# Output adds ahead of low parts, last slopes on VectorE, two Strassen products between the last down products

## The chip, the cores and the metric

The kernel runs on one core of a Trainium2 chip. TensorE (PE) multiplies matrices into PSUM, 8 banks of 128 x 512 float32; VectorE (DVE), ScalarE (ACT) and GpSimd (POOL) do the elementwise work; SyncE (SP) issues the DMAs between device memory and SBUF. Each engine runs its own list of instructions in order, and engines wait for one another by semaphores. The metric is the device time of one execution in microseconds, the median of several.

## The reference

```python
def _attn_ref(q, k, v):                       # q, k, v: 2 x 8 heads x 576 x 64
    scores = scale * np.matmul(q, k.transpose(0, 1, 3, 2))
    kth = np.partition(scores, -32, axis=-1)[..., -32:-31]
    scores = np.where(scores >= kth, scores, -1e9)
    attn = np.exp(scores - np.max(scores, axis=-1, keepdims=True))
    return np.matmul(attn / (np.sum(attn, axis=-1, keepdims=True) + 1e-09), v)

def _moe_ref(x, w_in, w_out, alpha):          # x: 1152 x 512, d_ff 2048
    h = x @ w_in
    return (np.maximum(h, 0.0) + alpha * np.minimum(h, 0.0)) @ w_out

def _moe2_ref(x, w_a, w_b, w_out):            # d_ff 1536
    return ((x @ w_a) * (x @ w_b)) @ w_out

# attention, heads side by side -> _moe_ref -> _moe2_ref
```

All of it is float32.

## The kernel before

The 1152 tokens are nine tiles of 128. **Attention** goes over 36 head pairs; for each row VectorE finds the 32 largest scores by four rounds of MAX8 and MATCH_REPLACE8. **The first FFN** runs beside it, some steps behind: a tile's attention output is transposed (`turn_x`), multiplied by a quarter of w_in (`up`), sloped, transposed (`turn_g`) and multiplied by a quarter of w_out (`down`, in two halves of six matmuls) into one bank. Such a quarter is a sequence, 0 to 35; four make a tile. At the end of the ranking the sequences 30 to 35 are still to be finished. In matmuls that must be exact, a float32 operand is split into a high part (`hi_of_...`, a rounding copy on ScalarE) and a low part (`lo_of_...`, the difference, on VectorE or GpSimd), and three products hi x hi, hi x lo, lo x hi are summed.

**The slope** of a sequence in bank U: before, ScalarE's `halves_of_h` takes the two Relu halves for sequences up to `LAST_UP` = 31 and GpSimd's `slope_and_sum` multiplies by alpha and subtracts; from 32 on VectorE's `slope_and_sum` does it in two instructions from the bank. Whoever has read the bank last raises `u_free`, for which the next user of the bank (`up`, `turn_x`) waits, and `turn_g` too where VectorE did the slope.

**The second FFN** computes the two products with w_a and w_b as a 2 x 2 Strassen product: seven products a unit, numbered 1 to 7, run in the order of `M_ORDER`, with 7 sums of y (first FFN's output, transposed) and 7 of q (the weights), each split into high and low parts. A unit is (f, cb): one of 12 column blocks f of 128 and one of two token blocks (cb 0: four tiles, cb 1: five). Units run in the order of `UNITS`: (0,0), (1,0), (2,0), (0,1), (1,1), (2,1), (3,0), (3,1), then (4,0), (4,1), (5,0), ... The sums of q for f are GpSimd's `sums_of_q`, the high parts ScalarE's `hi_of_q`, the low parts VectorE's `lo_of_q`, a part of 1280 columns and two pure ones (no sum needed) of 256. The first product of a unit waits for `qlo_done`. ScalarE's `keep_products` and GpSimd's `differences` take three of a unit's banks into SBUF; VectorE's `mix` makes the result of a x b of a unit from the banks, in six instructions, the last two after the seventh product. The third product of the next unit waits for the end of `mix`.

**Output products** `times_w_o(g, t)` multiply tile t by the rows of w_o of two column blocks, group g; they use two banks in turn, and VectorE's `add_out` empties a bank into `o_sb` (a copy for g = 0, an add later) and raises `o_added`, for which the product after next waits. `O_AFTER` says after which unit which outputs are made; `Q_SUM_AT`, `Q_HI_AT`, `Q_LO_AT`, `WO_HI_AT`, `WO_LO_AT` say at which unit an engine does which split. After its `mix(u)` VectorE ran, in this order:

```python
                if u in Q_LO_AT:
                    lo_of_q(Q_LO_AT[u])
                if u in WO_LO_AT:
                    lo_of_wo(WO_LO_AT[u])
                for g, t in O_AFTER.get(u, []):
                    add_out(g, t)
```

All these orders are written out by hand, one list for each engine.

Of the kernel before, what the change touches and what calls it, by code (L numbers as in the profile page):

```python
# [5 lines left out]
P = 128  # L6
# [7 lines left out]
QUADS = 4  # L14
# [18 lines left out]
LAST_UP = LAST_STEP - FIRST_UP  # L33
AHEAD = {-2: [0, 1, 2, 3], -1: [4], 0: [5, 6, 7], 1: [8, 9, 10], 2: [11, 12, 13], 3: [14, 15], 4: []}
# [18 lines left out]
O_AFTER = {3: [(0, 0), (0, 1)], 4: [(0, 2), (0, 3)], 5: [(0, 4), (0, 5), (0, 6)], 6: [(0, 7), (0, 8)]}  # L53
# [7 lines left out]
def attention_ffn(nc, qT, kT, v, w_in, w_out, alpha, w_ab, w_o, out):  # L61
# [5 lines left out]
    with ctx:  # L67
# [59 lines left out]
        def pair_of(name, shape, offset):  # L127
            size = 4
            for n in shape[1:]:
# [13 lines left out]
        q_hi, q_lo, q_sum = zip(*(pair_of(f"q{s}", [P, 7, 2, P], place)  # L143
                                  for s, place in enumerate((reg_wout, reg_wout_lo, reg_q2))))
        assert q_size <= 4 * 2 * QUADS * DM
# [3 lines left out]
        w_raw = [at(f"w_raw{s}", [P, 2, DC, P], place) for s, place in enumerate((reg_raw, reg_alpha, reg_raw2))]  # L149
# [183 lines left out]
        def w_pure(f, m):  # L333

            raw = w_raw[f % RAWS]
            return raw[:, 0, 0:2, :] if m == 2 else raw[:, 1, 2:4, :]
# [149 lines left out]
        def _(pool):  # L486
# [56 lines left out]
            def step(i):  # L543
                chain, output, finished = pair(i + 1), pair(i), pair(i - 1)
                if chain is not None:
                    bound(chain)
                if output is not None and output.hp == PAIRS - 1:
                    denominator(output)
                if turning(i) is not None:
                    slope_and_sum(turning(i))  # L550
                if finished is not None and finished.hp == PAIRS - 1:
                    normalise(finished)
                for c in W_IN_AT.get(i - 1, []):
                    lo_of_w_in(c)
                for c in W_OUT_AT.get(i - 1, []):
                    lo_of_w_out(c)
                if turning(i) is not None and turning(i) >= RAW:
                    lo_of_g(turning(i))
                if x_turn(i) is not None:
                    lo_of_x(x_turn(i))  # L560
# [27 lines left out]
            slope_and_sum(LAST_UP)  # L588
            lo_of_x(TILES - 1)
            lo_of_g(LAST_UP)  # L590

# [5 lines left out]
            def sums_of_q(f):  # L597
                pool.wait_ge(raw_in[f % RAWS], 16 * (f // RAWS + 1))
                if f < 2:
                    pool.wait_ge(down_done, LAST_SEQ - 1)  # L600
# [40 lines left out]
        def _(act):  # L641
# [120 lines left out]
            def step(i):  # L762
                score, chain, output, finished = direct(i), pair(i + 1), pair(i), pair(i - 1)
                ahead_now = AHEAD.get(i, [])
                if turning(i) is not None:
# [129 lines left out]
            def hi_of_q(f):  # L895
                act.wait_ge(q_summed, f + 1)
                nc.scalar.activation(q_hi[f % QS][:, 0:5, :, :], q_sum[f % QS][:, 0:5, :, :], ACT.Copy)
                nc.scalar.activation(q_hi[f % QS][:, 5, :, :], w_pure(f, 2), ACT.Copy)
                nc.scalar.activation(q_hi[f % QS][:, 6, :, :], w_pure(f, 5), ACT.Copy).then_inc(qhi_done, 1)
# [24 lines left out]
            halves_of_h(LAST_UP)  # L924
# [12 lines left out]
            evict_yT(EARLY)  # L937
            parts_of_g(LAST_UP + 3)
            hi_of_q(0)
            parts_of_g(LAST_SEQ)  # L940
            hi_of_y(1, 3)
            hi_of_q(1)
            evict_y(TILES - 1)
            hi_of_q(2)
            keep_products(0)
            evict_yT(TILES - 1)
            hi_of_y(1, 5)
            hi_of_y(1, 4)
            keep_products(1)
            hi_of_g2(0)  # L950
            hi_of_y(1, 2)
            hi_of_y(1, 1)
            hi_of_wo(0)
            hi_of_y(1, 6)
            hi_of_y(1, 7)
            hi_of_wo(1)
            for u in range(2, len(UNITS)):
# [10 lines left out]
        def _(dve):  # L968
# [82 lines left out]

            def lo_of_q(f):
                dve.wait_ge(qhi_done, f + 1)
                nc.vector.tensor_tensor(q_lo[f % QS][:, 0:5, :, :], q_sum[f % QS][:, 0:5, :, :],
                                        q_hi[f % QS][:, 0:5, :, :].bitcast(f32), ALU.subtract)
                nc.vector.tensor_tensor(q_lo[f % QS][:, 5, :, :], w_pure(f, 2), q_hi[f % QS][:, 5, :, :].bitcast(f32),
                                        ALU.subtract)
                nc.vector.tensor_tensor(q_lo[f % QS][:, 6, :, :], w_pure(f, 5), q_hi[f % QS][:, 6, :, :].bitcast(f32),
                                        ALU.subtract).then_inc(qlo_done, 1)
# [27 lines left out]
            def add_out(g, t):  # L1087
                n = O_ORDER.index((g, t))
                dve.wait_ge(o_full, n + 1)
                if g == 0:  # L1090
                    dve.wait_ge(ylo_done[1], 7)
# [6 lines left out]
            def slope_and_sum(seq):  # L1098
# [3 lines left out]
                dve.wait_ge(sum_done, LAST_UP + 1)  # L1102
# [11 lines left out]
            for m in SUM_ORDER[0]:  # L1114
                sum_of_y(0, m)
            lo_of_y(0, 3)
            lo_of_y(0, 4)
            lo_of_y(0, 2)
            lo_of_y(0, 1)
            slope_and_sum(LAST_UP + 1)  # L1120
            lo_of_g(LAST_UP + 1)
            lo_of_y(0, 5)
            lo_of_y(0, 6)
            lo_of_y(0, 7)
            slope_and_sum(LAST_UP + 2)
            lo_of_g(LAST_UP + 2)
            slope_and_sum(LAST_UP + 3)
            lo_of_g(LAST_UP + 3)
            slope_and_sum(LAST_SEQ)
            lo_of_q(0)  # L1130
            lo_of_g(LAST_SEQ)
            sum_of_y(1, 5)
            lo_of_y(1, 3)
            lo_of_q(1)
            lo_of_q(2)
            mix(0)
            lo_of_y(1, 5)
            sum_of_y(1, 2)
            sum_of_y(1, 1)
            lo_of_y(1, 4)  # L1140
            mix(1)
            lo_of_y(1, 2)
            lo_of_y(1, 1)
            lo_of_wo(0)
            lo_of_y(1, 6)
            lo_of_y(1, 7)
            lo_of_wo(1)
            for u in range(2, len(UNITS)):
                mix(u)
                if u in Q_LO_AT:  # L1150
                    lo_of_q(Q_LO_AT[u])
                if u in WO_LO_AT:
                    lo_of_wo(WO_LO_AT[u])
                for g, t in O_AFTER.get(u, []):
# [4 lines left out]
        def _(pe):  # L1159
# [106 lines left out]
            def turn_g(seq):  # L1266
                if seq <= LAST_UP:
# [204 lines left out]
            up(LAST_SEQ)  # L1472
            turn_g(LAST_SEQ)
            down(LAST_SEQ - 1)
            down(LAST_SEQ)
            for u in range(len(UNITS)):
                for m in M_ORDER:
# [45 lines left out]
```

## Time and profile before

| | |
|---|---|
| median of 3 runs | 655.46 us (654.37 to 657.58) |
| the profiled execution | 657.9 us, span 656.1 us |
| mean granted clock of TensorE | 0.971 |
| TensorE busy | 602.1 us (92%) |
| VectorE busy | 525.4 us (80%) |
| ScalarE, GpSimd busy | 369.0 us (56%), 326.7 us (50%) |

The span is from the first to the last instruction of one profiled execution. A busy share is a mean over stages with different limits. VectorE is the fullest engine while the ranking runs, to about 355 us; the units of the second FFN run from 417.67 us to the end.

### The profile page before, as it was taken

The page shows a single profiled execution, that of the slowest core. Times are in us where ns is not written, and L with a number is a line of the kernel's source. Part 1 is how long each engine was busy: PE and PEld are TensorE (multiplying, and loading weights), DVE is VectorE, ACT ScalarE, POOL GpSimd, SP SyncE. Part 2 cuts the span into 40 slices and gives each one's busy share as a digit, 9 for nine tenths or more (in the row PEclk, how much of TensorE's full clock was granted, in tenths as well). Part 3 has the DMA queues.
Part 4 walks back from the last instruction along what each step waited for, and adds up shares of the span by engine and source line. Part 5 has one row for each costly group of instructions (what it writes and reads, how often), then busy time and mean ns, then how long its engine had stood idle before and what let it go on. Part 6 is the DMA issues. An engine that isn't in the chain of part 4 may idle for free.

```text
span 656.1 us, 11705 instructions
## 1 busy us (share of the span) xinstructions
PE 602.1 (92%) x4332; PEld 497.3 (76%) x4332; DVE 525.4 (80%) x1010; ACT 369.0 (56%) x682; POOL 326.7 (50%) x343
## 2 busy tenths in 40 slices
PE   7687699999999999998999989779898989989998
PEld 6554576766788877877777867679787979979896
DVE  6999999999999999999995074994564774767545
ACT  4799777688887787877667343442332323323220
POOL 0045164257595445536445544855565663657331
PEclk8898999999999999999999989889898999999999
DMA  8999652242133322233230312400011110201003
GB/s 298 360 374 380 208 196 75 96 138 70 53 108 107 117 61 89 80 111 114 78 82 31 109 52 95 131 0 1 33 32 65 37 32 29 65 1 33 1 0 145
DMA packets 32679, 67.07 MB, mean 102 GB/s; under 512 B 2800, under 2 KB 10992, under 8 KB 32496
## 3 DMA queue, kind: packets, MB, share of 16 engines
q1 hardware_dynamic: 32480, 66.27, 30.4%
q8 instruction: 35, 0.57, 0.4%
q14 instruction: 20, 0.16, 0.1%
q10 hardware_dynamic: 144, 0.07, 0.0%
HBM read 52.69 MB, written 13.63 MB: 101 GB/s over the span
## 4 chain that ended last, share of the span: by engine, by line
DVE 58%; PE 32%; issue 6%; POOL 3%; ACT 1%; DVEq 0%; POOLq 0%
DVE top L982 25%; DVE work L990 23%; PE ps L1434 5%; PE ps L1435 5%; PE ps L1436 5%; PE ps L1453 3%; PE ps L1455 3%; PE ps L1454 3%; DVE y_lo L1049 1%; PE ps L1301 1%; PE ps L1260 1%; PE ps L1262 1%; PE ps L1302 1%; PE ps L1303 1%; PE ps L1261 1%
## 5 line engine op out<-in xcount | busy, mean ns | idle before, releaser
L982 DVE MAX8 top<-work 128x8 f32<-128x576 f32 x210 | 148.7, 752 | 0.0
L913 ACT ACTIVATE m_sb<-ps 128x256 f32<-128x256 f32 (+1 forms) x72 | 29.2, 410 | 148.1 <-PE ps L1436 148.1
L1434 PE MATMUL ps<-y_hi,q_hi 128*128 128x256 f32 (+1 forms) x336 | 102.1, 304 | 5.5 <-DVE g_f L1085 4.7
L990 DVE MATCH_REPLACE8 work<-top,work 128x576 f32<-128x576 f32 x140 | 103.3, 748 | 0.0
L1435 PE MATMUL ps<-y_lo,q_hi 128*128 128x256 f32 (+1 forms) x336 | 101.5, 302 | 0.0
L1436 PE MATMUL ps<-y_hi,q_lo 128*128 128x256 f32 (+1 forms) x336 | 101.5, 302 | 0.0
L1434 PEld LDWEIGHTS ps<-y_hi,q_hi 128*128 128x128 f32 x336 | 66.1, 197 | 7.7 <-DVE g_f L1085 3.9
L683 ACT ACTIVATE p_sb<-s_sb,ends 128x576 f32<-128x576 f32 x72 | 55.9, 779 | 25.2 <-POOL span L511 25.1
L614 POOL TENSOR_TENSOR m_sb<-m_sb 128x256 f32<-128x256 f32 (+1 forms) x24 | 22.1, 922 | 94.3 <-ACT m_sb L913 94.3
L607 POOL TENSOR_TENSOR q_sum<-w_raw 128x256 f32<-128x256 f32 x60 | 58.6, 1012 | 18.3 <-PE ps L1303 18.3
L1435 PEld LDWEIGHTS ps<-y_lo,q_hi 128*128 128x128 f32 x336 | 66.0, 196 | 1.0
L1260 PE MATMUL ps<-win_hi,xT_parts 128*128 128x512 f32 x144 | 60.6, 421 | 6.5 <-issue 3.5
L508 POOL TENSOR_SCALAR ends<-top 128x4 f32<-128x4 f32 x36 | 7.1, 199 | 118.8 <-DVE top L982 104.5
L1436 PEld LDWEIGHTS ps<-y_hi,q_lo 128*128 128x128 f32 x336 | 65.8, 196 | 0.0
L1073 DVE TENSOR_TENSOR m_sb<-ps,m_sb 128x256 f32<-128x256 f32 (+1 forms) x24 | 11.0, 456 | 63.9 <-PE ps L1436 61.9
L541 POOL TENSOR_TENSOR g_parts<-gT,g_parts 128x512 fp32r<-128x512 f32 x24 | 31.2, 1300 | 55.9 <-ACT gT L742 55.9
L1262 PE MATMUL ps<-win_hi,xT_parts 128*128 128x512 f32 x144 | 57.9, 402 | 0.0
L1261 PE MATMUL ps<-win_lo,xT_parts 128*128 128x512 f32 x144 | 57.2, 397 | 0.0
L689 ACT ACTIVATE p_sb<-p_sb,span 128x576 f32<-128x576 f32 x72 | 56.0, 778 | 0.0
L1453 PE MATMUL ps<-wo_hi,g_hi 128*128 128x512 f32 x108 | 43.6, 403 | 11.6 <-DVE o_sb L1095 8.4
L990 DVE MATCH_REPLACE8 work<-top,s_sb 128x576 f32<-128x576 f32 x70 | 51.6, 748 | 0.0
L1209 PEld LDWEIGHTS ps<-ident,p_sb 128*128 128x128 f32 x288 | 35.7, 143 | 18.4 <-issue 9.7
(126 smaller groups left out, 1645.4 us busy)
## 6 DMA issues: line engine op xcount, KB each, us to landing
v_sb<-in_v SPq DMA_DIRECT2D x36, 320.0 KB, 2.9
s_dram<-keep_sb SPq DMA_DIRECT2D x16, 576.0 KB, 6.0
s_sb<-s_dram SPq DMA_DIRECT2D x16, 576.0 KB, 4.0
k_sb<-in_kT SPq DMA_DIRECT2D x23, 288.0 KB, 3.2
w_raw<-in_w_ab SPq DMA_DIRECT2D x12, 512.0 KB, 3.5
win_raw<-in_w_in SPq DMA_DIRECT2D x4, 1024.0 KB, 8.3
wout_raw<-in_w_out SPq DMA_DIRECT2D x4, 1024.0 KB, 10.1
wo_sum<-in_w_o SPq DMA_DIRECT2D x12, 256.0 KB, 2.9
```

Of the source, the lines that this page charges most:

```text
L607: last = nc.gpsimd.tensor_tensor(q_sum[f % QS][:, Q_SLOT[m], :, :], one, two, sign)
L683: nc.scalar.activation(p_sb[:, pair.par, c, :], s_sb[:, pair.slot, c, :], ACT.Prelu, alpha=BIG, bias=ends[:, pair.bound, c, 1:2], scale=SC ...
L689: nc.scalar.activation(p_sb[:, pair.par, c, :], p_sb[:, pair.par, c, :], ACT.Exp, bias=span[:, pair.bound, c:c + 1], accum_out=sums[:, pai ...
L982: largest = nc.vector.max(top32[:, pair.par, c, 8 * r:8 * r + 8], work[:, c, :] if r else s_sb[:, pair.slot, c, :])
L990: nc.vector.match_replace(work[:, c, :], top32[:, pair.par, c, 8 * r:8 * r + 8], work[:, c, :] if r else s_sb[:, pair.slot, c, :], -3.0e38)\
L1260: nc.tensor.matmul(ps[:, U, :], xT_hi[:, k, :], win_hi[:, k, cols], start=(k == 0), stop=False)
L1261: nc.tensor.matmul(ps[:, U, :], xT_hi[:, k, :], win_lo[:, k, cols], start=False, stop=False)
L1262: done = nc.tensor.matmul(ps[:, U, :], xT_lo[:, k, :], win_hi[:, k, cols], start=False, stop=(k == DC - 1))
L1434: nc.tensor.matmul(place, w_hi, t_hi, start=opens and k == 0, stop=False, skip_group_check=True)
L1435: nc.tensor.matmul(place, w_hi, t_lo, start=False, stop=False, skip_group_check=True)
L1436: done = nc.tensor.matmul(place, w_lo, t_hi, start=False, stop=k == 1, skip_group_check=True)
L1453: nc.tensor.matmul(place, g_hi, hi[:, :], start=(f % 2 == 0), stop=False)
```

## The change

- VectorE takes the slopes of sequences 30 and 31 (`BY_DVE` = 30), the low part of the last x tile and the low part of g of sequence 31; ScalarE's halves and GpSimd's instructions for them go. On VectorE they stand among the sums of y.
- The high and low parts of q for the first two column blocks lie in other places, so that `sums_of_q(0)` needs one down product less to be done. The two pure parts of q become one instruction of 512 columns on ScalarE and on VectorE, and VectorE takes the pure part first (`lo_of_q_pure`, then `lo_of_q_sums`).
- On TensorE, the transpose of sequence 35 goes between the halves of down(34), and two products of unit 0, (0, 3) and (0, 2), between down(34) and down(35).
- The first four outputs, before after units 3 and 4, follow unit 2. VectorE's lists around units 0 to 2 are in another order: low parts of w_o after mix(1), q(2) after mix(0).
- After `mix(u)` from unit 3 on VectorE runs the low part of w_o, the first add, the pure low part of q, the second add, the 1280-column low part of q, and then the other adds.

```diff
 LAST_UP = LAST_STEP - FIRST_UP
+BY_DVE = LAST_UP - 1
 AHEAD = {-2: [0, 1, 2, 3], -1: [4], 0: [5, 6, 7], 1: [8, 9, 10], 2: [11, 12, 13], 3: [14, 15], 4: []}
...
 WO_LO_AT = {2 * f - f % 2 + 1: f for f in range(2, FC2)}
-O_AFTER = {3: [(0, 0), (0, 1)], 4: [(0, 2), (0, 3)], 5: [(0, 4), (0, 5), (0, 6)], 6: [(0, 7), (0, 8)]}
+O_AFTER = {2: [(0, 0), (0, 1), (0, 2), (0, 3)], 5: [(0, 4), (0, 5), (0, 6)], 6: [(0, 7), (0, 8)]}
 for _g in range(1, GROUPS - 1):
...
         reg_q2 = reg_win + 4 * 2 * 7 * 2 * N_OF[1]
-        q_hi, q_lo, q_sum = zip(*(pair_of(f"q{s}", [P, 7, 2, P], place)
-                                  for s, place in enumerate((reg_wout, reg_wout_lo, reg_q2))))
-        assert q_size <= 4 * 2 * QUADS * DM
+        q_hi, q_lo, q_sum = zip(*(
+            (at(f"q{s}_hi", [P, 7, 2, P], hi, f32r), at(f"q{s}_lo", [P, 7, 2, P], lo, f32r),
+             at(f"q{s}_sum", [P, 7, 2, P], lo)) for s, (hi, lo) in enumerate((
+                 (reg_wout, reg_wout_lo), (reg_wout + q_size // 2, reg_wout_lo + q_size // 2),
+                 (reg_q2, reg_q2 + q_size // 2)))))
+        assert q_size // 2 <= 4 * QUADS * DM and q_size <= 4 * 2 * QUADS * DM
         reg_gf = reg_q2 + q_size
...
         reg_raw2 = reg_gf + 16 * N_OF[1]
-        w_raw = [at(f"w_raw{s}", [P, 2, DC, P], place) for s, place in enumerate((reg_raw, reg_alpha, reg_raw2))]
+        w_ends = [at(f"w_ends{s}", [P, 2, 3 * DC * P // 2], place) for s, place in enumerate((reg_raw, reg_alpha, reg_raw2))]
+        w_raw = [raw[:, :, :].rearrange("p a n -> p (a n)")[:, 0:2 * DC * P].rearrange("p (c k n) -> p c k n", c=2, k=DC)
+                 for raw in w_ends]
         assert reg_raw2 + 8 * DC * P + 8 * DM <= reg_wout
...
-        def w_pure(f, m):
-            raw = w_raw[f % RAWS]
-            return raw[:, 0, 0:2, :] if m == 2 else raw[:, 1, 2:4, :]
+        def w_pure(f):
+            return w_ends[f % RAWS][:, :, 0:2 * P].rearrange("p m (k n) -> p m k n", k=2)
...
                     denominator(output)
-                if turning(i) is not None:
+                if turning(i) is not None and turning(i) < BY_DVE:
                     slope_and_sum(turning(i))
...
                     turn_step(i)
-            slope_and_sum(LAST_UP)
-            lo_of_x(TILES - 1)
-            lo_of_g(LAST_UP)
...
                 if f < 2:
-                    pool.wait_ge(down_done, LAST_SEQ - 1)
+                    pool.wait_ge(down_done, LAST_SEQ - 2 + f)
                 elif f < QS:
...
                 ahead_now = AHEAD.get(i, [])
-                if turning(i) is not None:
+                if turning(i) is not None and turning(i) < BY_DVE:
                     halves_of_h(turning(i))
...
                 nc.scalar.activation(q_hi[f % QS][:, 0:5, :, :], q_sum[f % QS][:, 0:5, :, :], ACT.Copy)
-                nc.scalar.activation(q_hi[f % QS][:, 5, :, :], w_pure(f, 2), ACT.Copy)
-                nc.scalar.activation(q_hi[f % QS][:, 6, :, :], w_pure(f, 5), ACT.Copy).then_inc(qhi_done, 1)
+                nc.scalar.activation(q_hi[f % QS][:, 5:7, :, :], w_pure(f), ACT.Copy).then_inc(qhi_done, 1)
...
-            halves_of_h(LAST_UP)
             evict_x_turn(TILES - 1)
...
             evict_yT(EARLY)
+            hi_of_q(0)
             parts_of_g(LAST_UP + 3)
-            hi_of_q(0)
             parts_of_g(LAST_SEQ)
+            hi_of_q(1)
             hi_of_y(1, 3)
-            hi_of_q(1)
             evict_y(TILES - 1)
-            hi_of_q(2)
             keep_products(0)
             evict_yT(TILES - 1)
+            hi_of_q(2)
             hi_of_y(1, 5)
...
             hi_of_g2(0)
+            hi_of_wo(0)
+            hi_of_wo(1)
             hi_of_y(1, 2)
             hi_of_y(1, 1)
-            hi_of_wo(0)
+            keep_products(2)
+            hi_of_g2(1)
             hi_of_y(1, 6)
             hi_of_y(1, 7)
-            hi_of_wo(1)
-            for u in range(2, len(UNITS)):
+            for u in range(3, len(UNITS)):
                 keep_products(u)
...
+            def lo_of_q_pure(f):
+                dve.wait_ge(qhi_done, f + 1)
+                nc.vector.tensor_tensor(q_lo[f % QS][:, 5:7, :, :], w_pure(f), q_hi[f % QS][:, 5:7, :, :].bitcast(f32),
+                                        ALU.subtract)
+            def lo_of_q_sums(f):
+                nc.vector.tensor_tensor(q_lo[f % QS][:, 0:5, :, :], q_sum[f % QS][:, 0:5, :, :],
+                                        q_hi[f % QS][:, 0:5, :, :].bitcast(f32), ALU.subtract).then_inc(qlo_done, 1)
             def lo_of_q(f):
-                dve.wait_ge(qhi_done, f + 1)
-                nc.vector.tensor_tensor(q_lo[f % QS][:, 0:5, :, :], q_sum[f % QS][:, 0:5, :, :],
-                                        q_hi[f % QS][:, 0:5, :, :].bitcast(f32), ALU.subtract)
-                nc.vector.tensor_tensor(q_lo[f % QS][:, 5, :, :], w_pure(f, 2), q_hi[f % QS][:, 5, :, :].bitcast(f32),
-                                        ALU.subtract)
-                nc.vector.tensor_tensor(q_lo[f % QS][:, 6, :, :], w_pure(f, 5), q_hi[f % QS][:, 6, :, :].bitcast(f32),
-                                        ALU.subtract).then_inc(qlo_done, 1)
+                lo_of_q_pure(f)
+                lo_of_q_sums(f)
...
                 if g == 0:
-                    dve.wait_ge(ylo_done[1], 7)
+                    dve.wait_ge(ylo_done[0 if t < 4 else 1], 7)
                     nc.vector.tensor_copy(o_sb[:, t, :], ps[:, GT + n % 2, :]).then_inc(o_added, 1)
...
                 dve.wait_ge(gt_full, seq)
-                dve.wait_ge(sum_done, LAST_UP + 1)
+                dve.wait_ge(sum_done, BY_DVE)
                 nc.vector.scalar_tensor_tensor(neg[:, :], ps[:, U, :], 0.0, alpha_sb[:, q * 512:(q + 1) * 512],
...
-            for m in SUM_ORDER[0]:
-                sum_of_y(0, m)
+            def lo_of_x(tile):
+                dve.wait_ge(u_free, turn_use(tile) + 1)
+                nc.vector.tensor_tensor(xT_lo, ytok[:, :].rearrange("p (a n) -> p a n", a=DC), xT_hi.bitcast(f32),
+                                        ALU.subtract).then_inc(xlo_done, 1)
+            slope_and_sum(BY_DVE)
+            sum_of_y(0, 2)
+            sum_of_y(0, 1)
+            slope_and_sum(LAST_UP)
+            lo_of_x(TILES - 1)
+            sum_of_y(0, 5)
+            lo_of_g(LAST_UP)
+            sum_of_y(0, 6)
+            sum_of_y(0, 7)
             lo_of_y(0, 3)
             lo_of_y(0, 4)
+            slope_and_sum(LAST_UP + 1)
             lo_of_y(0, 2)
             lo_of_y(0, 1)
-            slope_and_sum(LAST_UP + 1)
             lo_of_g(LAST_UP + 1)
             lo_of_y(0, 5)
+            slope_and_sum(LAST_UP + 2)
             lo_of_y(0, 6)
             lo_of_y(0, 7)
-            slope_and_sum(LAST_UP + 2)
             lo_of_g(LAST_UP + 2)
             slope_and_sum(LAST_UP + 3)
+            lo_of_q(0)
             lo_of_g(LAST_UP + 3)
             slope_and_sum(LAST_SEQ)
-            lo_of_q(0)
+            sum_of_y(1, 5)
             lo_of_g(LAST_SEQ)
-            sum_of_y(1, 5)
+            lo_of_q(1)
             lo_of_y(1, 3)
-            lo_of_q(1)
+            mix(0)
             lo_of_q(2)
-            mix(0)
             lo_of_y(1, 5)
...
             sum_of_y(1, 1)
+            mix(1)
+            lo_of_wo(0)
+            lo_of_wo(1)
             lo_of_y(1, 4)
-            mix(1)
             lo_of_y(1, 2)
             lo_of_y(1, 1)
-            lo_of_wo(0)
+            mix(2)
+            add_out(0, 0)
             lo_of_y(1, 6)
+            add_out(0, 1)
             lo_of_y(1, 7)
-            lo_of_wo(1)
-            for u in range(2, len(UNITS)):
+            add_out(0, 2)
+            add_out(0, 3)
+            for u in range(3, len(UNITS)):
+                tiles = O_AFTER.get(u, [])
                 mix(u)
-                if u in Q_LO_AT:
-                    lo_of_q(Q_LO_AT[u])
                 if u in WO_LO_AT:
                     lo_of_wo(WO_LO_AT[u])
-                for g, t in O_AFTER.get(u, []):
+                for g, t in tiles[0:1]:
+                    add_out(g, t)
+                if u in Q_LO_AT:
+                    lo_of_q_pure(Q_LO_AT[u])
+                for g, t in tiles[1:2]:
+                    add_out(g, t)
+                if u in Q_LO_AT:
+                    lo_of_q_sums(Q_LO_AT[u])
+                for g, t in tiles[2:]:
                     add_out(g, t)
...
             def turn_g(seq):
-                if seq <= LAST_UP:
+                if seq < BY_DVE:
                     pe.wait_ge(sum_done, seq + 1)
...
             up(LAST_SEQ)
+            down_half(LAST_SEQ - 1, 0)
             turn_g(LAST_SEQ)
-            down(LAST_SEQ - 1)
+            down_half(LAST_SEQ - 1, 1)
+            product(0, 3)
+            product(0, 2)
             down(LAST_SEQ)
             for u in range(len(UNITS)):
-                for m in M_ORDER:
+                for m in M_ORDER[0 if u else 2:]:
                     if u == 1 and m == M_ORDER[0]:
...
```

## Rows read from the trace of the kernel before

**Rows 1.** The profile page, busy time and busy tenths in 40 slices of the span.

```profile
PE 602.1 (92%) x4332; PEld 497.3 (76%) x4332; DVE 525.4 (80%) x1010; ACT 369.0 (56%) x682; POOL 326.7 (50%) x343
...
PEclk8898999999999999999999989889898999999999
```

**Rows 2.** TensorE's waits from 376 to 642 us: us in total, times, longest.

```profile
PE ps L1453 <- DVE o_sb L1095: 8.4, 4, 2.4
PE ps L1434 <- DVE g_f L1085: 4.7, 3, 2.7
PE ps L1453 <- DVE o_sb L1092: 3.3, 1, 3.3
PE ps L1301 <- DVE xT_parts L1112: 2.4, 1, 2.4
PE ps L1278 <- DVE pos L1106: 1.5, 1, 1.5
PE ps L1278 <- POOL pos L537: 1.5, 1, 1.5
PE ps L1260 <- POOL xT_parts L528: 1.1, 1, 1.1
```

**Rows 3.** Windows: busy us of each engine; after POOL the granted clock, DMA share, GB/s.

```profile
407.44:417.67 10.23, 7.86 (x29) 6.09 (x29) 8.89 (x8) 4.79 (x9) 10.23 (x10) 0.83 0.25 91
464.62:472.31 7.69, 4.41 (x21) 3.30 (x19) 6.69 (x9) 0.04 (x1) 4.64 (x5) 1.00 0.21 70
481.56:487.72 6.16, 6.16 (x44) 6.15 (x42) 2.19 (x5) 3.60 (x7) 4.31 (x5) 1.00 0.28 85
487.72:491.14 3.42, 2.90 (x14) 2.07 (x12) 3.39 (x7) 0.00 (x0) 0.00 (x0) 1.00 0.00 0
496.28:503.22 6.94, 4.50 (x21) 3.35 (x19) 5.82 (x9) 0.00 (x0) 5.27 (x6) 0.98 0.17 48
503.22:510.81 7.59, 7.59 (x43) 7.59 (x42) 2.18 (x5) 4.12 (x8) 3.03 (x3) 0.79 0.06 25
510.81:513.56 2.75, 2.75 (x15) 2.26 (x13) 2.47 (x5) 0.00 (x0) 0.00 (x0) 1.00 0.00 0
535.46:543.53 8.07, 5.63 (x21) 4.22 (x19) 5.82 (x8) 0.00 (x0) 5.27 (x6) 0.81 0.21 67
574.50:581.34 6.84, 4.41 (x20) 3.31 (x19) 5.82 (x9) 0.00 (x0) 5.27 (x6) 1.00 0.01 2
612.15:617.64 5.49, 4.42 (x21) 3.31 (x19) 4.45 (x9) 0.00 (x0) 0.22 (x1) 1.00 0.00 0
```

**Rows 4.** VectorE's timeline: start, length, instruction, count, idle time before and its end.

```profile
377.14 6.33 DVE L1044 TENSOR_TENSOR y_sum<-yT 128x512 f32<-128x512 f32 x5 [16.12 <-DMA yT<-y_dram]
...
387.68 0.69 DVE L1103 SCALAR_TENSOR_TENSOR neg<-ps,alpha_sb 128x512 f32<-128x512 f32 x1 [0.71 <-PE ps L1262]
...
411.94 1.21 DVE L1112 TENSOR_TENSOR xT_parts<-gT,xT_parts 128x512 fp32r<-128x512 f32 x1
...
465.84 1.99 DVE L1054 TENSOR_TENSOR q_lo<-q_sum,q_hi 128x1280 fp32r<-128x1280 f32 x1
467.75 0.94 DVE L1056 TENSOR_TENSOR q_lo<-w_raw,q_hi 128x256 fp32r<-128x256 f32 x1
...
488.94 1.48 DVE L1054 TENSOR_TENSOR q_lo<-q_sum,q_hi 128x1280 fp32r<-128x1280 f32 x1
490.34 0.42 DVE L1056 TENSOR_TENSOR q_lo<-w_raw,q_hi 128x256 fp32r<-128x256 f32 x1
...
491.01 1.28 DVE L1095 TENSOR_TENSOR o_sb<-ps,o_sb 128x512 f32<-128x512 f32 x2
```

**Rows 5.** TensorE's timeline in the handover: x transpose, third product of unit 2.

```profile
377.82 0.61 PE L1247 MATMUL ps<-ident,x_sb 128*128 128x128 f32 x4
...
433.98 0.39 PE L1434 MATMUL ps<-y_hi,q_hi 128*128 128x256 f32 x1 [2.72 <-DVE g_f L1085]
```

**Rows 6.** GpSimd's timeline from 400 us: the first three sums of q.

```profile
402.88 15.36 POOL L607 TENSOR_TENSOR q_sum<-w_raw 128x256 f32<-128x256 f32 x15 [18.26 <-PE ps L1303]
```

## The prediction

> **What bounds the kernel now.** I read the busy slices of the page first: TensorE is at 92% of the span, and its granted clock is 1.0 nearly throughout, with dips [rows 1]. VectorE is full until about 355 us (the ranking) and the diff leaves that stretch alone, so only what follows can move. There TensorE is the engine to follow, and the second view is what it waits for from 376 us on [rows 2]. Three kinds of wait make up almost all of it: output products (L1453) that wait for VectorE to empty their bank, 8.4 + 3.3 = 11.7 us in five waits; Strassen products (L1434) that wait for VectorE's mixing, 4.7 us in three; and in the handover from the first FFN to the second 2.4 + 1.5 + 1.5 + 1.1 = 6.5 us.
>
> The third view is the same stretch cut at the unit boundaries [rows 3]. Two outputs take 2.75 us when nothing stops them, so three should take 4.12; the five stretches with three outputs before the last group take 7.69, 6.94, 8.07, 6.84 and 5.49. Part of the excess is clock: the unit behind the stretch at 496 us takes 7.59 us at a granted clock of 0.79, the same work undisturbed (481 us) 6.16 at 1.00. So a wait of 2.4 us can cost about 1.4 us more in half clock after it; the stretch at 574 us kept its clock. Granted clock 0.5 is 1.2 GHz, 1.0 is 2.4.
>
> The fourth view says why: VectorE finishes a unit's mixing about 1.2 us after its last product, then runs the low parts of q (465.84 to 469.47, or 488.94 to 491.01) and only then the adds that free the banks [rows 4].
>
> **The change, part by part.**
>
> *Adds ahead of low parts, units 8, 12, 16, 20 (the second to fifth stretch of three outputs).* Count from the end of the unit's products. Mixing ends at 1.2; the first output is in its bank at about 1.6 (1.37 of products and some 0.2 for the notice). New order: first add 1.6 to 2.25 (two adds take 1.28 [rows 4]); TensorE wants that bank at 2.75. So the wait is gone, whatever the low parts take, since these q are wanted only two units later. Saved: 6.94 - 4.12 = 2.82, the half clock behind it 7.59 - 6.16 = 1.43, then 8.07 - 4.12 = 3.95, 6.84 - 4.12 = 2.72 and 5.49 - 4.12 = 1.37 [rows 3]: **12.3 us**. Lower bound: were the first add still behind one contended part of 1.2 us (411.94 in [rows 4]), it would end at 3.45 and each of four would keep 0.7: 9.5.
>
> *Unit 5 (first stretch of three outputs).* Here q(3) is wanted by the very next unit. VectorE: mixing to 1.2; low part of w_o 1.15; add 0.65 (3.0); pure low part of q, now one of 512 columns, 1.15 beside GpSimd's sums (4.15); add (4.8); the 1280-column part 1.9 (6.7). TensorE's third output waits about 0.3, then the first product of unit 6 waits until 6.75, where it started at 7.69 before [rows 3]. Saved: **1.0 us**; the wait changes its name from the add to q_lo. Bounds: 0 (parts 1 us dearer) and 2.4 (the shorter wait leaves the clock up in unit 6, 1.4 us more).
>
> The row behind these prices: one 256-column part takes 0.94 us at 467.75, where GpSimd makes its sums, and 0.42 at 490.34, where it rests [rows 4]. The Trainium skill (SBUF, State Buffer, "Who interferes with whom") says that a VectorE instruction with two SBUF inputs and a GpSimd one that reads SBUF exclude each other for a whole instruction. That speaks against the change, which gives VectorE more such instructions; if each of three here stood behind a whole GpSimd sum of about 1.0 us (15 in 15.36 us [rows 6]) instead of the half microsecond of the rows, unit 6 would start at 8.2 and the 1.0 would be a loss of 0.5. The trace agrees with the exclusion, and the half microsecond decides my sum.
>
> *Unit 7 (two outputs, then unit 8 wants q(4) at once).* Before: the three low parts come right after mixing and end at 3.3; unit 8 starts at 3.42, 0.67 later than the two outputs need [rows 3]. Now: add 1.6 to 2.25, pure part 0.65 (2.9), second add from its output at 2.95 to 3.6, the 1280-column part 1.4 (5.0). Unit 8 starts at 5.05: **1.65 us lost**, and the wait of 2.3 is of the size after which the clock fell, so I add 1.4: **3.1 lost**. Bounds: 1.65 (clock stays) and 4.1 (both parts contended).
>
> *Handover, start.* VectorE takes the slopes of sequences 30 and 31 and the low parts of the last x and g from GpSimd, and ScalarE's two Relu halves go. Slope 30 falls into VectorE's idle time before 377.14 and costs nothing. Slope 31 stands behind two sums of y that need the y loads, landed at 377.14 [rows 4]. It is 0.69 a half: two sums at 0.65 and two halves end at 379.85. It frees bank U, which the last x transpose needs; TensorE gets there at 377.82 [rows 5] and did not wait before. New wait about 2.05, and 0.4 more for the low part of x; against 1.5 + 1.1 before [rows 2]. Saved: **0.5** (with TensorE's sequencing between); a tie more than a gain.
>
> *Handover, middle.* GpSimd's sums of q(0) waited 18.26 us for a down product and started at 402.88 [rows 6]; they now need the product before it and come some 6 us earlier, so q(0) is split before sequence 35. The last transpose of g goes between the halves of down(34): its wait of 1.5 for the slope is filled. Two products of unit 0 go between the last downs, and the last low part of g no longer follows q(0): the 2.4 goes. The stretch from 407.44 takes 10.23 us at 0.83 [rows 3]; its 24 downs at 0.229 (2.75 / 12), transposes 0.4 and the wait 2.4 explain 8.3, so 1.9 is half clock. New: the low part of g(34) stands behind q(0) on VectorE (1.15 + 1.9 contended, then 1.2), which holds down(34) some 1.1. Saved: 1.5 + 2.4 + 1.9 - 1.1 = **4.7**.
>
> *Units 0 to 3.* Of the 4.7 of waits for mixing, the one before unit 2's third product was 2.7 at 433.98 [rows 2, 5]; the other two, 2.0 together, go: the outputs after unit 2 give mixing time, and q(2) follows mix(0). Then VectorE does between mix(0) and the end of mix(1): q(2) 2.9, a part of y 1.3, two sums 2.6, mixing 2.4, that is 9.2, less some 0.8 where GpSimd rests, say 8.4, while TensorE has seven products of 0.69 (six matmuls of half of 0.229), 4.8. That wait becomes about 3.6. Net 2.0 - 0.9: **1.1**. The four outputs after unit 2 find their adds nearly in time.
>
> Handover in all 0.5 + 4.7 + 1.1 = 6.3. Lower bound 4 (six VectorE parts between 400 and 430 us at half a microsecond more each), upper 10 (two falls of the clock less, 1.4 to 1.9 each). ScalarE's merged copies and the new places of q cost nothing: ScalarE is far from busy here.
>
> **Sum.** 12.3 + 1.0 - 3.1 + 6.3 = 16.5 us. The profiled execution took 657.9 (span 656.1, 1.8 around it), which would become 641.4; it lay 2.4 above the median of the runs, 655.46, from which I forecast **639.0**.
>
> **Rivals.**
> 1. *The clock holds* at units 6 and 8 and once in the handover: 16.5 + 3 x 1.4 = 20.7 saved, **634.8**. For: 574 us kept its clock after the same wait [rows 3]. Against: two of three such waits did not. 0.17.
> 2. *VectorE's queue is the bound of the handover*: the waits only move from line to line between 377 and 440 (x transpose, g(34), mix(1)), and its 6.3 shrinks to 1: **644.3**. For: the new wait behind the y loads and the 3.6 are real in my sum already. 0.16.
> 3. *The adds are hidden anyway*: TensorE then waits at the same places for q_lo, the 12.3 goes as well and the time is within 0.5% of 655.5. Against: these q have two units, over 10 us, to spare. 0.06.
> 4. *Slower*: the late 1280-column part stalls TensorE in every pair of units as at unit 8, 3.1 us at each of eight places, 25 us against 19.6 saved, **661**. It decides from the point where VectorE ends q later than the second next unit begins, 6.7 against about 13 us. 0.03.
> Forecast: 0.58.
>
> **The range.** The forecast's own bounds are 4 + 0 - 4.1 + 9.5 = 9.4 and 10 + 2.4 - 1.65 + 12.3 = 23 saved, 646 and 632.4. That takes in rivals 1 and 2; I give 632 to 645. Half a percent, 3.3 us, is about what a measurement of this kernel can tell from no change: faster 0.91, same 0.06, slower 0.03.
>
> **What would show it.** Right, if TensorE's waits of output products for adds fall from 11.7 to under 2 us and the four later stretches of three outputs take about 4.1; if two waits for q_lo of about 2 us each stand before units 6 and 8, the second with a fall of the clock; if the last x transpose waits about 2 us for VectorE's slope; if unit 5 begins about 7 us earlier than 464.62 - 6.16 = 458.5. Wrong, if the clock falls elsewhere, if down(34) or mix(1) waits much longer than 1.1 and 3.6, or if q_lo waits recur after unit 8.

## The result and the profile after

The changed kernel takes 639.88 us (median of 4, 638.24 to 640.51) against 656.0 before (median of 4): a ratio of 0.9751, 95% interval 0.9719 to 0.9783. The forecast was 639.0, range 632 to 645. The profiled execution took 638.24 us (span 636.3); the spans differ by 19.8, more than the medians' 16.1, since the profiled execution of before lay 1.9 above its median and this one 1.6 below.

TensorE's busy tenths and clock, from the page of the changed kernel (answers to [rows 1]):

```profile
PE 595.8 (94%) x4332; PEld 492.9 (77%) x4332; DVE 513.2 (81%) x1004; ACT 365.6 (57%) x666; POOL 314.5 (49%) x337
...
PEclk9998799999999999999999999999999999999999
```

TensorE's waits in the changed kernel, from 376 to 642 us (answers to [rows 2]; L1464 is the first matmul of a Strassen product, L1483 of an output product, L1277 the x transpose, L1331 a down product):

```profile
PE ps L1464 <- DVE q_lo L1060: 3.9, 3, 2.2
PE ps L1464 <- DVE g_f L1091: 3.9, 1, 3.9
PE ps L1277 <- DVE pos L1112: 1.5, 1, 1.5
PE ps L1331 <- DVE g_parts L1118: 0.6, 1, 0.6
PE ps L1483 <- issue: 0.4, 1, 0.4
PE ps L1483 <- DVE o_sb L1098: 0.2, 1, 0.2
```

The reader is to see which rows of [rows 2] have no successor: the output products' 11.7 us of waits for adds are 0.2. What is left has new names: q_lo in three places (before units 6, 8 and 21), one wait for mixing, 1.5 at the x transpose. The 0.4 that the profile puts down to no engine stands before the outputs after unit 5 and is taken up below.

Windows of the changed kernel at its own unit boundaries (answers to [rows 3]: the outputs after unit 5, unit 6, the outputs after 7, unit 8, the outputs after 8, unit 9, the outputs after 20; the outputs after 5, 7 and 20 with the wait behind them):

```profile
457.37:463.16 5.79, 4.64 (x18) 3.20 (x18) 5.76 (x9) 0.00 (x0) 4.34 (x5) 1.00 0.01 3
463.16:468.31 5.15, 5.15 (x43) 5.15 (x44) 1.73 (x4) 3.45 (x6) 2.80 (x3) 1.00 0.30 102
477.21:482.30 5.09, 2.91 (x15) 2.07 (x13) 4.65 (x7) 0.00 (x0) 0.00 (x0) 1.00 0.00 0
482.30:487.44 5.14, 5.14 (x42) 5.14 (x43) 1.18 (x3) 2.29 (x5) 2.80 (x3) 1.00 0.33 105
487.44:491.55 4.11, 4.11 (x21) 3.38 (x19) 3.64 (x8) 0.00 (x0) 4.11 (x6) 1.00 0.00 0
491.55:497.70 6.15, 6.15 (x43) 6.15 (x42) 3.50 (x6) 4.03 (x7) 3.08 (x4) 1.00 0.28 85
...
592.68:597.78 5.10, 4.28 (x20) 3.21 (x19) 4.63 (x9) 0.00 (x0) 0.22 (x1) 1.00 0.01 2
```

Three outputs take the undisturbed 4.11 us (so also after units 12 and 16), and unit 9 has its full clock. After unit 7 the stretch has grown from 3.42 to 5.09. VectorE's timeline there (answers to [rows 4]) is the new order: add, pure part, add, 1280 columns, and TensorE goes on at 482.30 when the last one ends.

```profile
478.79 0.69 DVE L1101 TENSOR_TENSOR o_sb<-ps,o_sb 128x512 f32<-128x512 f32 x1 [0.28 <-PE ps L1485]
479.40 0.68 DVE L1056 TENSOR_TENSOR q_lo<-w_ends,q_hi 128x512 fp32r<-128x512 f32 x1
480.15 0.69 DVE L1101 TENSOR_TENSOR o_sb<-ps,o_sb 128x512 f32<-128x512 f32 x1
480.76 1.48 DVE L1060 TENSOR_TENSOR q_lo<-q_sum,q_hi 128x1280 fp32r<-128x1280 f32 x1
```

The handover in windows, of the changed kernel: from the first down product after the ranking to the start of the next up product, that up product, to unit 0's third product, to unit 3.

```profile
371.21:383.03 11.82, 10.14 (x51) 7.84 (x49) 3.66 (x7) 2.69 (x6) 2.34 (x2) 1.00 0.63 172
383.03:385.87 2.84, 2.84 (x13) 2.33 (x13) 2.31 (x5) 2.84 (x6) 0.00 (x0) 1.00 0.28 114
385.87:412.48 26.61, 25.96 (x129) 21.30 (x128) 19.58 (x25) 11.16 (x19) 14.82 (x15) 1.00 0.18 60
412.48:438.31 25.83, 21.79 (x143) 20.05 (x142) 22.91 (x35) 11.76 (x23) 14.31 (x11) 0.93 0.24 82
```

The same windows of the kernel before, at its times:

```profile
370.32:383.07 12.75, 10.16 (x51) 7.76 (x49) 5.93 (x5) 4.72 (x10) 9.96 (x7) 1.00 0.65 185
383.07:387.48 4.41, 4.41 (x12) 3.49 (x13) 3.73 (x5) 2.09 (x5) 1.46 (x1) 0.61 0.00 0
387.48:419.10 31.62, 27.74 (x129) 22.42 (x128) 19.94 (x23) 12.40 (x22) 15.36 (x15) 0.95 0.16 52
419.10:439.30 20.20, 16.49 (x121) 15.88 (x120) 18.82 (x25) 10.59 (x23) 13.44 (x10) 0.92 0.30 103
```

The first three give 0.93, 1.57 and 5.01 us. The fourth holds the first four outputs now (some 5.5 us, before they came later); to the start of unit 5 it is 38.15 us now (412.48 to 450.63) and 39.36 before, another 1.21. Together 8.7.

### The profile page after: what moved, and what is told of

It is laid out like the page before. It is cut to its first block, busy times and chain, and to the rows that moved or that the text cites. A ratio compares the mean times of both kernels' runs of the same rounds, so it can differ in the third digit from the quotient of the medians.

```text
span 636.3 us, 11677 instructions
## 1 busy us (share of the span) xinstructions
PE 595.8 (94%) x4332; PEld 492.9 (77%) x4332; DVE 513.2 (81%) x1004; ACT 365.6 (57%) x666; POOL 314.5 (49%) x337
## 4 chain that ended last, share of the span: by engine, by line
DVE 56%; PE 35%; issue 4%; POOL 3%; ACT 1%; DMA 1%; SPq 0%; DVEq 0%; POOLq 0%
DVE top L984 26%; DVE work L992 24%; PE ps L1464 6%; PE ps L1465 6%; PE ps L1466 6%; PE ps L1483 4%; PE ps L1484 4%; PE ps L1485 4%; POOL q_sum L609 1%; DVE q_lo L1060 1%; PE ps L1331 1%; DVE top L1008 1%; DMA yT<-y_dram 1%; PE ps L1333 1%; PE ps L1332 1%
## 5 line engine op out<-in xcount | busy, mean ns | idle before, releaser
L1464 PE MATMUL ps<-y_hi,q_hi 128*128 128x256 f32 (+1 forms) x336 | 100.7, 300 | 7.9 <-DVE q_lo L1060 3.9
L1465 PE MATMUL ps<-y_lo,q_hi 128*128 128x256 f32 (+1 forms) x336 | 100.0, 298 | 0.0
L1466 PE MATMUL ps<-y_hi,q_lo 128*128 128x256 f32 (+1 forms) x336 | 100.0, 298 | 0.0
L1464 PEld LDWEIGHTS ps<-y_hi,q_hi 128*128 128x128 f32 x336 | 64.4, 192 | 10.3 <-DVE q_lo L1060 5.2
L609 POOL TENSOR_TENSOR q_sum<-w_ends 128x256 f32<-128x256 f32 x60 | 57.3, 985 | 20.5 <-PE ps L1333 20.1
L1465 PEld LDWEIGHTS ps<-y_lo,q_hi 128*128 128x128 f32 x336 | 64.4, 192 | 0.7
L1466 PEld LDWEIGHTS ps<-y_hi,q_lo 128*128 128x128 f32 x336 | 64.3, 191 | 0.0
L616 POOL TENSOR_TENSOR m_sb<-m_sb 128x256 f32<-128x256 f32 (+1 forms) x24 | 20.1, 837 | 83.2 <-ACT m_sb L914 83.2
L546 POOL TENSOR_TENSOR g_parts<-gT,g_parts 128x512 fp32r<-128x512 f32 x23 | 29.7, 1292 | 58.7 <-ACT gT L744 58.7
L984 DVE MAX8 top<-s_sb 128x8 f32<-128x576 f32 x70 | 49.2, 749 | 0.0
```

The lines of the kernel that those rows point to most:

```text
L609: last = nc.gpsimd.tensor_tensor(q_sum[f % QS][:, Q_SLOT[m], :, :], one, two, sign)
L984: largest = nc.vector.max(top32[:, pair.par, c, 8 * r:8 * r + 8], work[:, c, :] if r else s_sb[:, pair.slot, c, :])
L1464: nc.tensor.matmul(place, w_hi, t_hi, start=opens and k == 0, stop=False, skip_group_check=True)
L1465: nc.tensor.matmul(place, w_hi, t_lo, start=False, stop=False, skip_group_check=True)
L1466: done = nc.tensor.matmul(place, w_lo, t_hi, start=False, stop=k == 1, skip_group_check=True)
```

## Experiments

Ratios are to the kernel before, run beside each of these on the same chip; what a run saves is reckoned from its ratio.

**The add order alone, on the kernel before.** The two parts of 256 columns stay two.

```diff
...
             for u in range(2, len(UNITS)):
+                tiles = O_AFTER.get(u, [])
                 mix(u)
-                if u in Q_LO_AT:
-                    lo_of_q(Q_LO_AT[u])
                 if u in WO_LO_AT:
                     lo_of_wo(WO_LO_AT[u])
-                for g, t in O_AFTER.get(u, []):
+                for g, t in tiles[0:1]:
+                    add_out(g, t)
+                if u in Q_LO_AT:
+                    lo_of_q_pure(Q_LO_AT[u])
+                for g, t in tiles[1:2]:
+                    add_out(g, t)
+                if u in Q_LO_AT:
+                    lo_of_q_sums(Q_LO_AT[u])
+                for g, t in tiles[2:]:
                     add_out(g, t)
```

> The kernel before with nothing changed but VectorE's order after mix(u): low part of w_o, first add, pure low parts of q, second add, 1280-column low part, other adds. Theory (the add order works by itself, at the four stretches of three outputs): these fall from 6.94, 8.07, 6.84 and 5.49 us to about 4.1, 4.1, 4.1 and 5.1 (the last keeps a wait for q(11)), unit 5's stretch from 7.69 to about 6.5, unit 7's grows from 3.42 to 5.1; with the clock no longer falling at units 9 and 13, 10 to 11 us less than before. Rival (the waits only move from the add to q_lo unless the handover is changed too): within 2 us of before.

645.59 us, ratio 0.9849 (0.9826 to 0.9871): 9.9 less. Its waits:

```profile
PE ps L1447 <- DVE g_f L1091: 6.4, 3, 2.8
PE ps L1447 <- DVE q_lo L1060: 4.6, 3, 2.2
...
PE ps L1466 <- DVE o_sb L1098: 0.2, 1, 0.2
```

The waits for adds go without any help from the handover; the waits for q_lo are the order's own price. The stretches of three outputs take 6.27, 4.11, 4.11, 4.11 and 5.09 us and the one after unit 7 takes 5.08, as expected. The rival falls.

**The changed kernel with the old order** after `mix(u)` (the diff above backwards, for units from 3 on; the pure part stays one instruction).

> The changed kernel with the order after mix(u) as it was (q, w_o, adds) for units from 3 on; handover changed. Theory (parts add up): 10 to 11 us more than the changed kernel, some 650 us, 5 to 6 us less than before; waits of output products for adds back at some 8 to 10 us. Rival (the gain is the handover's): within 3 us of the changed kernel.

646.8 us, ratio 0.9872 (0.9847 to 0.9897): the handover and the rest save 8.4 alone. That is more than the 5 to 6 expected, and the two parts sum to 18.3 where the whole saves about 16. An excess of 2 is no more than the three intervals (1.5 to 2.1 us to either side) allow, but the outputs after unit 8 and unit 9 show a part of it:

```profile
488.20:494.45 6.25, 4.40 (x20) 3.31 (x19) 5.23 (x8) 0.00 (x0) 5.38 (x6) 1.00 0.18 57
494.45:500.61 6.16, 6.16 (x44) 6.16 (x43) 2.19 (x5) 4.03 (x7) 3.03 (x3) 1.00 0.07 27
```

With the pure part as one instruction the old order's wait is 1.84 us, not 2.44, as VectorE is done with q 0.6 us sooner, and in this profile the clock did not fall behind it. So the merged part, which I priced only at unit 5, is worth 0.6 after units 8, 12 and 16 under the old order (0.1 after unit 20 and nothing after unit 5, 7.75 for 7.69), and the add order buys that again.

**The last slopes back** on ScalarE and GpSimd (`BY_DVE = LAST_UP + 1`; GpSimd's three calls and ScalarE's halves put back, VectorE's four calls taken out).

> The changed kernel with the slopes of 30 and 31, the last low part of x and that of g(31) back on ScalarE and GpSimd. Theory (the slopes' place is a tie on the wait, 1.5 + 1.1 for 1.5 + 0.2, and decides whether the clock falls at the next up product): 0.9 us more if the clock holds, 2.5 if it falls; the wait at the x transpose goes. Rival (the move is what frees GpSimd for the sums of q): 4 us more or above, with GpSimd's first sum of q later than 395.3 us by over 2.

641.72 us, ratio 0.9781 (0.9759 to 0.9803), not told from the changed kernel by time. By the profile the start of the handover takes 12.47 us, against 11.82, and the clock held in the up product behind it. Its waits there:

```profile
PE ps L1309 <- POOL pos L542: 1.2, 1, 1.2
PE ps L1291 <- POOL xT_parts L533: 1.1, 1, 1.1
```

GpSimd's first sum of q begins at 395.44, where the changed kernel's begins at 395.29: the rival falls. Moving the slopes is the small term.

**The two products behind the last down product**: `product(0, 3)` and `product(0, 2)` after `down(LAST_SEQ)`.

> The changed kernel with the two products of unit 0 behind the last down product. Theory (they fill the wait for the last low part of g): a wait of 0.9 us in front of down(35), 1 us more in time, 2.5 if the clock falls behind it. Rival (down(35) would not have waited any more, since q(0) is out of the way): no change within 0.3 us.

640.54 us, ratio 0.9769 (0.9748 to 0.979); no difference by time. The profile has the wait:

```profile
PE ps L1464 <- DVE g_f L1091: 3.4, 1, 3.4
...
PE ps L1331 <- DVE xT_parts L1118: 0.8, 1, 0.8
```

0.8 us stands in front of down(35), as expected, but the wait for mixing shrinks from 3.9 to 3.4, since VectorE is late there anyway. So most of what filling that wait gains is given back at the mixing.

**The first outputs after units 3 and 4 again**, `lo_of_y(1, 6)` and `(1, 7)` before `mix(2)`.

> The changed kernel with the first four outputs back after units 3 and 4 (two each), the two last parts of y in front of mix(2). Theory (they only give mix(2) time): a wait of about 0.9 us for mix(2) before unit 3's third product, 1 us more in all, 2.4 if the clock falls. Rival (their place is a main part of the handover's gain): 3 us more or above.

641.55 us, ratio 0.9783 (0.9757 to 0.981). The waits for mixing become 4.8 in three, 0.7 of it in unit 3, where 0.9 was expected. The time, about 2 us more than the changed kernel's by the ratios, is inside the noise.

**mix(1) ahead of three y instructions** on VectorE:

```diff
+            mix(1)
             lo_of_y(1, 5)
             sum_of_y(1, 2)
             sum_of_y(1, 1)
-            mix(1)
```

> The changed kernel with mix(1) ahead of one low part and two sums of y on VectorE, so that unit 2's third product can start without them. Theory (VectorE's whole queue from 409 to 434 us is the bound, so a wait taken away in one place comes back in the next): the wait of 3.9 us before that product falls below 1, a wait of about 3 us appears among the first four outputs, the time stays within 1 us. Rival (the order around mix(1) costs the 3.9): 3 to 4 us less.

638.32 us, ratio 0.9739 (0.9716 to 0.9761): no gain that can be told.

```profile
PE ps L1464 <- ACT m_sb L914: 2.3, 1, 2.3
...
PE ps L1464 <- DVE g_f L1091: 0.9, 1, 0.9
```

The 3.9 becomes 0.9, and 2.3 come back, not among the outputs as I wrote but at unit 2's fourth product: ScalarE's eviction stands behind high parts of y that wait for the delayed sums. Unit 3 starts 67.46 us after the first down product, against 67.10 (438.31 - 371.21). The theory holds in its sum; its place was wrong.

**Slope 31 ahead of the two sums of y.**

```diff
+            slope_and_sum(LAST_UP)
             sum_of_y(0, 2)
             sum_of_y(0, 1)
-            slope_and_sum(LAST_UP)
```

> The changed kernel with the slope of sequence 31 ahead of the two sums of y on VectorE, so that it does not wait for the y loads. Theory: the wait at the last x transpose goes from 1.5 us to below 0.3 and the up product after it begins some 1.2 us earlier; of this up to 1.2 us reaches the end. Rival (the handover is bound further on by VectorE's queue): the wait before unit 2's third product grows by as much and the time stays.

638.31 us, ratio 0.9726 (0.9703 to 0.9748).

```profile
PE ps L1464 <- DVE g_f L1091: 3.9, 1, 3.9
...
PE ps L1277 <- DVE pos L1112: 0.2, 1, 0.2
```

The wait at the x transpose goes from 1.5 to 0.2, the wait for mixing stays 3.9, and unit 3 starts after 65.67 us, 1.4 earlier (the four other profiles with this handover code, the changed kernel twice, the old add order and the q due below, lie between 66.46 and 67.81). The time alone doesn't tell it from the changed kernel. The rival falls: VectorE's chain from the sums of q on moves forward with TensorE.

**Low parts of q where they are due.**

```diff
-Q_LO_AT = {5: 3, 7: 4, 8: 5} | {2 * f - 2: f for f in range(6, FC2)}
+Q_LO_AT = {5: 3, 6: 4, 8: 5} | {2 * f - 2: f for f in range(6, FC2 - 1)} | {2 * FC2 - 5: FC2 - 1}
...
-                if u in WO_LO_AT:
+                if u in WO_LO_AT and u != 5:
                     lo_of_wo(WO_LO_AT[u])
...
                     lo_of_q_pure(Q_LO_AT[u])
+                if u == 5:
+                    lo_of_q_sums(Q_LO_AT[u])
...
-                if u in Q_LO_AT:
+                if u in Q_LO_AT and u != 5:
                     lo_of_q_sums(Q_LO_AT[u])
...
+                if u == 5:
+                    lo_of_wo(WO_LO_AT[u])
```

> The changed kernel with the low parts of q where they are due: q(4) one unit earlier (after mix(6)), q(11) one unit earlier (after mix(19)), and at unit 5 q(3) whole behind the first add, the low part of w_o last. Theory (the three waits for q_lo, 0.9 + 2.2 + 0.8, are the price of the add order where q is due at once): units 5, 7 and 20 lose 0.9, 1.7 and 1.0 us, 3.6 us less in all, and no clock falls behind unit 7. Rival (the low parts then hold the adds of unit 6 and 19): within 1 us of the changed kernel.

634.6 us, ratio 0.9679 (0.9658 to 0.9701): some 5 less than the changed kernel. The stretches after units 5, 7 and 20:

```profile
456.92:462.15 5.23, 4.32 (x18) 3.27 (x19) 4.88 (x7) 0.00 (x0) 3.82 (x5) 1.00 0.01 3
476.48:479.28 2.80, 2.80 (x13) 2.33 (x14) 2.21 (x5) 0.00 (x0) 0.00 (x0) 1.00 0.02 6
589.51:593.62 4.11, 4.11 (x21) 3.39 (x20) 2.62 (x6) 0.00 (x0) 0.27 (x1) 1.00 0.00 0
```

0.6, 2.3 and 1.0 us less than 5.79, 5.09 and 5.10, 3.8 in all. It has a price: in unit 7 the low parts of q(4) now fall into GpSimd's sums of q, and the unit takes 6.45 us where it took 6.15. The rest of the time's gain, about 1, fits the fall of the clock that unit 8 no longer risks (below), but no run shows it apart. At unit 5, where 0.9 was expected, the wait for q_lo stays 0.9, and what goes is the hold of the third output by an add.

**Both of the last two together, and the changed kernel again on the same chip.**

> The slope of 31 first and the low parts of q where they are due, together, on the changed kernel. Theory (two places apart from each other, both ahead of work that TensorE would do at once): the gains add up, about 1.4 + 4.5 us less than the changed kernel, 633 to 634 us. Rival (the wait before unit 2's third product takes the first of them back): as with the low parts of q alone, 634.6.

> The changed kernel once more, beside the last one on the same chip. Theory (whether the clock falls behind the 2.2 us wait at unit 8 is chance): median within 639 to 641, the same waits, and unit 8 at either 5.1 or 6.6 us. Rival (the clock's fall depends on the kernel): unit 8 at 5.14 as in the first profile, and all runs within 0.1%.

633.05 us, ratio 0.9667 (0.9654 to 0.968), and 640.3 us, ratio 0.9775 (0.976 to 0.9791). The first takes 7.2 us less than the repeat beside it, 1.1%, where 1.4 + 4.5 were expected: the gains add up, and the fall of the clock that the repeat's profile has at unit 8 is gone with the wait. Its executions lie within 632.87 to 633.33. The repeat has the same waits, but at unit 8 (outputs after 7, then the unit):

```profile
477.63:482.72 5.09, 2.91 (x15) 2.07 (x13) 4.65 (x7) 0.00 (x0) 0.00 (x0) 1.00 0.00 0
482.72:489.33 6.61, 6.61 (x43) 6.61 (x44) 1.18 (x3) 2.30 (x5) 3.40 (x4) 0.74 0.23 82
```

The same code, the same wait of 2.2 us, and 6.61 us at a clock of 0.74 where the first profile had 5.14 at 1.00. Of the eight profiles that have this wait, the clock fell in five.

## Why the prediction was right

The mechanism held but for q(11) after unit 20 and the price of contention at unit 5; that the time came so near is in part luck. By the spans, term by term:

| term | forecast | profile |
|---|---|---|
| units 8, 12, 16, 20 | 12.3 | 11.5 |
| unit 5, and unit 6 behind it | 1.0 | 1.3 + 1.35 |
| unit 7, and unit 8 behind it | -3.1 | -1.7 + 0 |
| handover | 6.3 | 8.7 |
| not forecast (units 11, 15, 19) | 0 | -0.6 |

The sum is 20.6; the changed execution reached the first down product after the ranking 0.9 us later (371.21 against 370.32), which leaves 19.7 of the 19.8 between the spans (the other profiles reach it between 370.2 and 371.1, so this is scatter). The forecast was 16.5, and the medians differ by 16.1. The luck is in this: the terms were priced in one execution of before, with the falls of the clock that it had, and the sum was taken off the median of others; which falls those had, on either side, no trace shows. In the profiled pair every row misses, by 0.6 to 2.4 us, and three of the five saved more than forecast.

*Units 8 to 20.* The step that failed is "these q are wanted only two units later". The last units run (10,0), (11,0), (10,1), (11,1), so q(11) is wanted right after unit 20: a wait of 0.8 us took the place of the one removed, and where 1.37 was to be saved, 0.39 was. The due places experiment takes it away again.

*Unit 5 and unit 7.* The hand count of VectorE's queue gave 5.05 for the outputs after unit 7, and 5.09 was measured; at unit 5 its order was right, but the pure part took 0.67 and the 1280-column part 1.47, not the 1.15 and 1.9 of contention (lines below), so the stretch fell by 1.9 (7.69 to 5.79), more than the 1.0. Unit 5 itself grew by 0.6 (450.63 to 457.37, 6.74 us for 6.16): without outputs ahead of it, GpSimd's low part of unit 4 ends only at 457.27, and the output products wait for it. That leaves 1.3. In unit 6 the clock held, the 1.35 of the upper bound. What I counted beside unit 7, the fall of the clock at unit 8, is no fixed term: it is 1.4 to 1.5 us in some executions and nothing in others. So rival 1 is not another mechanism but the other face of the forecast. The profiled execution kept its clock at all three places that rival 1 names, and the terms sum to 20.6, where rival 1 had 20.7; the median of 639.88 lies nearer to the forecast.

*Handover.* Start 0.9 and the middle 5.0, against 0.5 (of which the prediction's own waits, 2.6 less 2.45, give only 0.15) and 4.7. No run undoes the middle alone (the earlier q(0), the last transpose between the halves): its 5.0 rests on the waits of 1.5 and 2.4 that are gone and on the clock, 0.95 before and 1.00 now. As for the rest, the waits that I named are there, 1.5 for slope 31 (forecast 2.05), 0.6 for g(34) (1.1) and 3.9 for mix(1) (3.6). Most of the rest, 1.57, is the up product at 383 us: 4.41 us at a clock of 0.61 before, 2.84 at 1.00 now; I had let that fall stand. That the change took it away is not shown: the old handover fell there again (the add order alone, 4.38 us at 0.62, behind waits of 0.9 + 1.1), but the changed kernel with the old slopes did not (2.82 at 1.00, behind 1.2 + 1.1). Behind the 3.9 for mix(1) the clock falls too, as it did there before (0.93 and 0.92 in the windows from unit 0's third product). Rival 2 is right at one place: mix(1) ahead, the products between the downs, and the four outputs early each moved little, as VectorE works nearly without a gap from 410 to 434 us (one wait of 1.6 us for GpSimd in it). It does not hold for what comes before, as slope 31 first shows.

*Rivals 3 and 4.* No q_lo wait recurs between units 8 and 20, and the add order alone gave 9.9 us.

*Contention.* I had priced each low part beside GpSimd's sums at half a microsecond more. The trace has two cases, a pure part in the handover and the two parts of q(3) after unit 5; the last line has GpSimd's sums beside these:

```profile
409.91 1.15 DVE L1056 TENSOR_TENSOR q_lo<-w_ends,q_hi 128x512 fp32r<-128x512 f32 x1 [0.70 <-ACT q_hi L900]
...
460.44 0.67 DVE L1056 TENSOR_TENSOR q_lo<-w_ends,q_hi 128x512 fp32r<-128x512 f32 x1
...
461.64 1.47 DVE L1060 TENSOR_TENSOR q_lo<-q_sum,q_hi 128x1280 fp32r<-128x1280 f32 x1
...
457.24 4.47 POOL L609 TENSOR_TENSOR q_sum<-w_ends 128x256 f32<-128x256 f32 x5
```

Alone a pure part takes 0.68 (479.40) and a sum 0.73. The part at 409.91 starts while a sum runs and takes half a microsecond more, as priced. The one at 460.44 starts just ahead of a sum and takes no more than alone; that sum takes 1.24, and ends at about the time the 1280-column part starts. All seven pure parts that meet GpSimd's sums from unit 5 on take 0.67 or 0.68, and the sum beside each 1.20 to 1.24: the one that starts second pays. The rule of the Trainium skill (SBUF, State Buffer, "Who interferes with whom") is borne out in that the two exclude each other, and a price of a whole GpSimd instruction each for VectorE is not.

The 0.6 not forecast is GpSimd's side of it. In unit 11 its five sums of q take 5.78 us, 5.15 in the kernel before, where alone they take 3.53 (unit 4), its later low part of g2 is late by that, and the output products wait for it: the unit takes 6.45 us, 6.26 before. VectorE's low parts fall into those sums; units 15 and 19 repeat it.

## What to carry to other kernels

Where one engine frees banks and also prepares operands, write down for each unit which of the two the matmuls want first; a rule for all units (adds first) is wrong at exactly the units whose operand is due at once, and moving that operand a unit earlier costs little where the engine has gaps (0.3 us in unit 7, against 2.3 saved after it). Take the due date from the order of units as it is written, the irregular ends too. When an instruction moves to another engine, look what it queues behind there: slope 31 behind two sums that wait for a load was worth 1.4 us by the profile.

## What the runs showed of the hardware

Whether the clock falls differs between executions of one kernel: behind the same wait of 2.2 us, unit 8 took 5.14 us at granted clock 1.00 in three profiles and 6.5 to 6.6 at 0.74 to 0.76 in five, and the changed kernel, profiled twice, showed both. The Trainium skill (TensorE: Matmul & The Clock Gate, "Part 1: The HAM clock gate") says that the clock's monitor runs free of the kernel, so that the point of change varies between runs; the two profiles of one kernel agree. With q due and slope first, the extremes of four executions lie 0.5 us apart, those of five of the changed kernel beside them 2.6; with q due alone they lie 1.7 apart, so that the kernel without that wait is steadier is not shown.

Where VectorE's pure low part and one of GpSimd's sums of q met, the one that started second took half a microsecond longer: 1.15 us for 0.68 in the handover, 1.24 for 0.73 after unit 5.
